# Attention and a routed MoE in one kernel: the last pair's v load, its block sums, and the store of zeros move to other places and queues

**Profile.** How to read it: one execution, slowest core, us unless ns; L and a number is a source line. 1 busy time by engine, 2 the same in 40 slices (tenths; PEclk the granted TensorE clock), 3 DMA queues, 4 the chain that set the end, 5 groups by cost and what they waited for, 6 DMA issues and landing times.

```text
span 209.8 us, 5007 instructions
## 1 busy us (share of the span) xinstructions
PE 187.1 (89%) x1784; PEld 159.5 (76%) x1784; DVE 119.9 (57%) x257; ACT 104.5 (50%) x238; POOL 80.4 (38%) x163
## 2 busy tenths in 40 slices
PE   0587999999999979898899799999999999999960
PEld 0465778787777757687799688899988899998850
DVE  3537997898977995799945690044594005640000
ACT  2356878798776932970534571135492134431110
POOL 6447953857555475500075002145001127100112
PEclk9999999999999995899999999999999999999995
DMA  5799989899897936999999907618420114200111
GB/s 150 192 205 241 233 138 242 161 218 223 172 263 213 279 65 219 333 369 349 405 368 402 357 10 230 273 53 291 157 100 23 40 41 113 82 3 0 50 50 50
DMA packets 35061, 38.62 MB, mean 184 GB/s; under 512 B 20128, under 2 KB 23712, under 8 KB 35040
## 3 DMA queue, kind: packets, MB, share of 16 engines
q1 hardware_dynamic: 33152, 32.44, 55.3%
q0 software_dynamic: 1680, 5.51, 7.4%
q10 hardware_dynamic: 208, 0.39, 0.6%
HBM read 29.68 MB, written 8.65 MB: 183 GB/s over the span
## 4 chain that ended last, share of the span: by engine, by line
PE 59%; DMA 12%; POOL 8%; issue 6%; SPq 5%; DVE 5%; ACT 2%; POOLq 1%; DVEq 0%
PE y_ps L1428 23%; PE h_ps L1394 18%; DMA vn<-in_v 7%; DMA qn<-in_q 5%; PE out_ps L1214 4%; PE prob_ps L1198 2%; PE score_ps L1184 2%; POOL xg L166 2%; PE turn_ps L1154 2%; SPq L352 2%; SPq L351 2%; PE score_ps L1173 2%; PE x_ps L1286 1%; DMA out<-y,scatter_idx 1%; POOL vfold L530 1%
## 5 line engine op out<-in xcount | busy, mean ns | idle before, releaser
L1029 DVE SCALAR_TENSOR_TENSOR h_lo<-h_ps,h_hi 128x384 fp32r<-128x384 f32 x24 | 13.2, 554 | 39.5 <-ACT h_hi L862 39.5
L712 POOL DMA_INDIRECT out<-y,scatter_idx x9 | 9.1, 1007 | 66.4 <-ACT y L871 66.4
L1394 PE MATMUL h_ps<-x_hi,w_hi 128*128 128x384 f32 x96 | 30.7, 340 | 0.8 <-DVE h_lo L1029 0.8
L1394 PE MATMUL h_ps<-x_lo,w_hi 128*128 128x384 f32 x96 | 30.2, 335 | 0.0
L1394 PE MATMUL h_ps<-x_hi,w_lo 128*128 128x384 f32 x96 | 30.1, 336 | 0.0
L1428 PE MATMUL y_ps<-w_hi,h_hi 128*128 128x512 f32 x72 | 28.2, 391 | 0.0
L1428 PE MATMUL y_ps<-w_hi,h_lo 128*128 128x512 f32 x72 | 28.1, 390 | 0.0
L1428 PE MATMUL y_ps<-w_lo,h_hi 128*128 128x512 f32 x72 | 28.1, 390 | 0.0
L775 ACT ACTIVATE prob<-score_ps,nmax 128x118 f32<-128x118 f32 x96 | 25.5, 362 | 3.3 <-DVE nmax L927 3.3
L862 ACT ACTIVATE h_hi<-h_ps 128x384 fp32r<-128x384 f32 x24 | 11.8, 492 | 30.7 <-PE h_ps L1394 30.7
L871 ACT ACTIVATE y<-y_ps,gate_now 128x512 f32<-128x512 f32 x9 | 6.2, 690 | 35.5 <-PE y_ps L1428 35.5
(11 more groups left out here) (187 smaller groups left out, 346.6 us busy)
## 6 DMA issues: line engine op xcount, KB each, us to landing
w_raw<-in_moe_w SPq DMA_DIRECT2D x24, 512.0 KB, 6.3
qn<-in_q SPq DMA_DIRECT2D x8, 384.0 KB, 5.8
vn<-in_v SPq DMA_DIRECT2D x8, 384.0 KB, 5.7
out<-zeros SPq DMA_DIRECT2D x1, 3072.0 KB, 15.8
vwin<-in_v SPq DMA_DIRECT2D x16, 176.0 KB
kn<-in_k SPq DMA_DIRECT2D x7, 384.0 KB, 4.1
x_rows<-x_tok SPq DMA_DIRECT2D x1, 1536.0 KB, 7.1
vwin<-in_v SPq DMA_DIRECT2D x16, 82.5 KB
```

The lines of the kernel that those rows point to most:

```text
L1029: dve.scalar_tensor_tensor(out=h_lo[:, g, :], in0=h_ps[g % 2][:, 0:CAP], scalar=0.0, in1=h_hi[:, g, :].bitcast(F32), op0=ALU.max, op1=ALU. ...
L1394: done = pe.matmul(h_ps[g % 2][:, 0:CAP], a[:, c, g * P:(g + 1) * P], b[:, c, :], start=first and at == 0, stop=last and at == len(order) - 1)
```

**Old kernel.**

| what | value |
|---|---|
| time, median of 3 | 211.52 us (210.96 to 212.25) |
| profiled execution, its own time | 211.55 us |
| its span in the trace | 209.8 us |
| PE busy | 187.1 us, 89% of the span |
| DVE, ACT, POOL busy | 119.9, 104.5, 80.4 us |
| granted TensorE clock, 80 to 90 us | 0.72 |
| the same, 90 to 195 us | 1.00 |
| DMA share, 80 to 90 us; 90 to 120 us | 0.90; 1.03 to 1.05 |
| store of zeros (3072 KB), issue to landing | 15.8 us |

**Reference program.**

```python
# attention: q, k, v are (2, 8, 768, 64), block 32, window 16
k_sum = k.reshape(B, H, nb, block, D).max(axis=3)
v_sum = v.reshape(B, H, nb, block, D).mean(axis=3)
# scores: keys within the window, and all 24 block summaries (+ log(block))
a = softmax(concat([where(mask_l, scale * q @ k.T, -1e9), scale * q @ k_sum.T + log(block)]))
x = (a @ concat([v, v_sum])).transpose(0, 2, 1, 3).reshape(1536, 512)
# mixture of experts: x (1536, 512), 8 experts, F = 1024, capacity = 384
expert_idx = argmax(x @ w_gate)            # gate_w: its softmax probability
disp[e, slot] = x[token]                   # first 384 tokens of each expert
y = relu(disp @ w1) @ w2
out[token] = gate_w * y[expert, slot]      # rows of tokens without a slot are 0
```

**Patch.** The last pair's v is loaded by SyncE right after that pair's q, ahead of the windows of pair 6 and of the early store of x, with the same wait for its buffer. The block sums of the last pair no longer go through `vsum`: ScalarE writes them from PSUM straight into the 12 tiles of `vwin`, in step 13 behind the exponentials of step 14, and GpSimd's copy behind the gather goes. The store of zeros into `out` leaves SyncE's queue, where it stood behind the w2 loads, and is issued from ScalarE's queue behind the fifth group of the first `up`.

```diff
@@ block.sync
                     load_v(sp, p - 1)
                     sp.wait_ge(q_turned, 2 * p - 2)
                     load_q(sp, p)
+                    if p == PAIRS - 1:
+                        sp.wait_ge(v_folded, 3 * p - 5)
+                        load_v(sp, p)
                     if p >= 3:
                         sp.wait_ge(pv_done, 2 * p - 4)
                     load_windows(sp, p - 1)
...
-                sp.wait_ge(v_folded, 3 * PAIRS - 8)
-                load_v(sp, PAIRS - 1)
                 sp.wait_ge(pv_done, STEPS - 4)
                 load_windows(sp, PAIRS - 1)
...
                 for c in range(W2_PARTS):
                     load_w2(sp, e, c)
-                sp.dma_start(out.rearrange("(p z) d -> p z d", p=P), zeros[:].unsqueeze(1).to_broadcast([P, N // P, DM])
-                             ).then_inc(out_zeroed, 16)
                 sp.wait_ge(x_stored, 16 * X_STORES)
@@ block.gpsimd
                 gather(pool, 0, early_token, first_served, TB * P)
-                spread_vsum(PAIRS - 1)
@@ block.scalar
+                def spread_last_vsum():
+                    last = PAIRS - 1
+                    act.wait_ge(vsum_done, last + 1)
+                    act.wait_ge(pv_done, 2 * last - 2)
+                    act.activation(vwin[last % 2][0:SUMS, :, :, 0:D],
+                                   turn_ps[1][0:SUMS, 0:2 * D].rearrange("n (h d) -> n h d", h=2).unsqueeze(1)
+                                   .to_broadcast([SUMS, TILES, 2, D]), ACT.Copy).then_inc(vsum_spread, 1)
...
-                    if half == 1 and pair + 1 < PAIRS:
+                    if half == 1 and pair + 2 < PAIRS:
                         copy_vsum(pair + 1)
...
                         exps(G + 1, 0)
                         exps(G + 1, 1)
+                    if G == STEPS - 3:
+                        spread_last_vsum()
...
                         if g % 2 == 0:
                             split_w2(i, g // 2, again)
+                        if g == 4 and not again:
+                            act.dma_start(out.rearrange("(p z) d -> p z d", p=P),
+                                          zeros[:].unsqueeze(1).to_broadcast([P, N // P, DM])).then_inc(out_zeroed, 16)
@@ block.tensor
                     if G == LAST:
-                        pe.wait_ge(vsum_copied, PAIRS)
+                        pe.wait_ge(vsum_spread, PAIRS)
```

**Effect.** Faster: a run takes 0.81% less time than it did.

| | median | ratio to before |
|---|---|---|
| before, timed beside the changed kernel | 212.64 us (210.96 to 214.30) | 1 |
| changed kernel | 211.09 us (209.63 to 215.42) | 0.9919, 95% interval 0.9889 to 0.9948 |

The kernel is 0.8% faster. The two profiled executions are almost equal, 211.55 and 211.45 us, although the medians are 1.55 us apart. So these two traces are read for what moved, and the times for how much.

The account below looks back on a forecast made before the run. One TensorE chain was taken as the bound, nearly gapless through the last attention pair. Terms of 0.5 us (spread) and 0.3 us (second gather) summed to 0.8 us, from 211.52 to 210.7 us, range 208.9 to 212.0 us.

Parts of the forecast that it names:

- 0.5 us for the spread: Attention step 14: ScalarE's idle time fits the block sums' copy, ending TensorE's 0.55 us wait for GpSimd; counted 0.5 us.
- 0.3 us for the zeros: Second gather: TensorE waits 1.06 us; storing zeros later lets weights come first but meets the gather; estimated 0.3 us.
- the part that was put at nothing: Loading the last v sooner: removes GpSimd's 2.67 us wait before the fold, mostly off the path; step 13 does not move.
- The sum: Whole kernel: 0.5 us at step 14 and 0.3 us at the second gather make 0.8 us, 211.52 to 210.7 us.
- The forecast's strongest way to a slower end: Second gather: zeros on their own queue take its bandwidth, tripling the 1.06 us wait; about 213.1 us; slower 0.14.
- the clock's dip: Attention values: granted clock low between 79.54, where values took 1.57 us, and 86.04, where they took 0.92 us.
- the bonus: Last attention steps: were the granted clock to stay up, about 2 us more would go; one chance in five.

**Why the prediction was right in direction and wrong in its reasons.**

**Main cause.** The changed kernel took 0.9919 of the time before (0.9889 to 0.9948), and the earlier load of the last v makes that gain: alone it gave 0.9908 (0.9869 to 0.9948), against 1.0001 (0.9960 to 1.0041) for the spread of the block sums on ScalarE alone and 0.9987 (0.9947 to 1.0028) for the moved zeros alone. Its way is seen in two traces: that of the early load alone, and that of the moved zeros alone, whose attention code is that of the kernel before. With v early the first expert's gather is issued at 78.71 in place of 79.97 us, TensorE's values of step 14 (its product of probabilities and v) begin at 84.21 in place of 85.47, and VectorE's last routing step at 96.39 in place of 97.65, each 1.26 us sooner; the executions took 211.33 and 212.81 us.

The forecast was 0.4% (211.52 to 210.7 us), all of it from the other two parts, 0.5 us for the spread and 0.3 us for the zeros. Neither was seen by itself, though the intervals cannot exclude gains as small as these. That the range (208.9 to 212.0 us) held the median of 211.09 us is luck: the part that was put at nothing made the gain.

**"Loading v sooner takes 2.67 us off GpSimd, and most of that is off the path, because the early tokens hang on VectorE."** This step failed, for the wait was on the path by two ways. The first is GpSimd's own: behind the fold stand its pick of the first expert, the loads of that choice into registers, and the gather. The chain that ended last in the trace before runs that way:

```profile
78.06 0.19 POOL first_expert L636
...
79.34 0.20 POOL gather_idx L161
...
80.54 0.33 POOL xg L166
```

The tokens were there at 78.93 us, 0.41 us ahead of that copy of the gather's addresses (`gather_idx`); after the change the copy follows the tokens by 0.18 us (77.51 to 77.69).

The second way is VectorE's. The tokens do hang on VectorE, but VectorE hung on GpSimd: its six one-hot instructions (they mark each token's slot, and from them TensorE makes the table of the first expert's tokens, which the gather reads), from 73.66 us on, ran beside the fold of v, from 73.64 us on. Source view of that line, VectorE, 72 to 78 us, before:

```profile
L1001 DVE TENSOR_SCALAR hot<-slots,position x6: 307/414/1362, 73.7 to 76.5; 128x384 bf16<-128x384 int16 x6
```

and after:

```profile
L1012 DVE TENSOR_SCALAR hot<-slots,position x6: 306/310/323, 73.7 to 74.9; 128x384 bf16<-128x384 int16 x6
```

The columns are the shortest, the median and the longest, in ns. Three of the six stood, for 1362, 789 and 504 ns, and each of them ended about 0.1 us after one of the fold's three instructions; the three between took 307 to 323 ns, as they do alone. Together that is 3.20 us against 1.47. The trace before had both numbers: its own second set of one-hot rows, at 99.06 us with GpSimd idle, took 1.47 us. In the changed kernel with the fold put back beside them, v long landed, they took 3.15 us and the early tokens came at 78.78 us, as before (78.74), and not at 77.32. The Trainium skill, "SBUF — State Buffer", section "Who interferes with whom", says that VectorE in its two-port modes and GpSimd share a port pair which one instruction holds to its end, while the other is blocked. The trace agrees in that VectorE waits for whole instructions of GpSimd and is not slowed evenly; in which mode VectorE ran, no run here shows.

To clear one of the two ways would have done little for the gather. With GpSimd's pick moved ahead of the fold in the kernel before, the one-hot rows still slow, it was issued at 80.47 us (80.54 before). With the rows fast but the fold late, GpSimd's own way would still end at about 80.3 us, an estimate from the 80.54 us of the chain above less the 0.26 us by which the fold's own instructions were longer beside VectorE's. The early v clears both, and the gather was issued 1.65 us sooner (80.54 to 78.89).

The w1 loads hang on the same pick and came sooner too. That the change does not need this is shown by a run of the changed kernel with w1 held back: 0.9907 (0.9868 to 0.9946). The pick and with it w1 sooner alone, in the kernel before, gave 0.9944 (0.9908 to 0.9980); by which way stays open, as do the shares when they act together. With the fold beside the one-hot rows and w1 still sooner the changed kernel took 0.9943 (0.9899 to 0.9988), the same part, so how much of the gain is the one-hot rows' is not shown.

**"The values of step 14 wait 0.55 us for GpSimd's spread; ScalarE can take it, and the steps behind keep 0.5 us."** The first half is right: ScalarE's copy took 1.43 us in its idle time, and the wait went. The size was wrong in both ways. The wait was only 0.55 us because TensorE itself was late, at a clock of 0.50 over 80 to 85 us; with the zeros alone moved, the same attention code and the clock up, it was 3.13 us. And almost nothing of it was kept: with the spread alone moved, TensorE waited 2.41 us for the first gather, VectorE's last routing step came at 97.38 us against 97.65 with the zeros alone moved, and the ratio was 1.0001. The sum had left out the first gather. In the trace before, TensorE reached it with no wait, but with little to spare: the last of its rows, issued at 83.46 us, landed 6.9 us later, at 90.4, and TensorE took them up at 90.80.

**What held the gain to 0.8%.** TensorE was 4.0 us sooner in step 14 and lost most of that at this gather, which landed 7.3 to 7.9 us after its issue, while the DMA engines moved 352 GB/s at a share of 0.97 (80 to 90 us). With the 1152 KB store of x, and what stands behind it in SyncE's queue, held until the gather had landed, the gather took 5.6 to 7.1 us, and the kernel 208.44 us, 0.9818 (0.9760 to 0.9876). The Trainium skill, "DMA: Bandwidth & Descriptors", section "Queues, rings and completion order", says that each DMA engine takes turns between the queues that have work for it, packet by packet; the run agrees in that transfers of another queue, taken out of the way, brought the gather in sooner.

**"TensorE waits 1.06 us for the second gather, so zeros stored later are worth 0.3 us."** The wait was put down to the wrong cause. It read "issue", with no releaser named. By its program TensorE waits there for VectorE's gate table (done at 116.46 us before), loads a register and enters the loop over experts. The transposes followed the gate table 1.25 us later before (117.71 - 116.46), 1.38 after, 1.24 with the zeros back on SyncE's queue and 1.47 us with only the zeros moved. The gather was no longer awaited: its last rows had landed at 116.2 us before (109.07 + 7.1), ahead of the gate table, and at 116.0 after (107.50 + 8.5), with the gate table at 116.2. So the later zeros could gain nothing there. The forecast's strongest way to a slower end, a tripled wait for this gather, did not come either: its slowest landing went from 7.9 to 8.5 us. The zeros landed 20.0 us after issue in place of 15.8 and held back the first scatter to 130.98 us (126.42 before), at no cost that the 92.1 us behind show. From VectorE's last routing step to the second expert the traces with moved zeros need 21.2 to 21.4 us (96.39 to 117.58 after the change; the one with w1 held, at the low clock, is left aside), those with the zeros in their old place 21.0 to 21.1 (96.67 to 117.71 before). If anything the move costs 0.1 to 0.3 us; why is not shown.

**"Nothing in the change fills the idle time before the clock's dip, so the bonus has one chance in five."** Its premise was wrong, by the same missed link. The idle time of 0.52 and 0.79 us ahead of the token table was the wait for the fold and for the norm behind the slow one-hot rows; both waits went, and the values of step 13 took 0.94 us in place of 1.57. That the one follows from the other is not shown: in two other traces TensorE had the same two waits, 0.71 and 0.54 us each time, and the values of step 13 took 1.57 us in one (the changed kernel with the fold put back) and 0.94 us in the other (the kernel before with the pick moved ahead). Nor was the bonus kept: the granted clock over 80 to 90 us rose from 0.72 to 0.97, while over 90 to 100 us, behind the waits for the gather, it fell from 1.00 to 0.85, and the last transposes of gathered rows took 1.11 us in place of 0.60.

**What to carry to other kernels.**

Before a wait is called off the path, follow what stands behind it on its own engine, and look at what that engine will run beside: here GpSimd's late fold held its own way to the gather and also fell on VectorE's critical instructions, and a second run of the same instructions elsewhere in the trace had the undisturbed price. After every link that is shortened, name the transfer that meets the chain next and how much it has to spare; a gather that just arrives in time is the next bound. A wait that the profile calls "issue" has no cause until an engine's last release and the sequencer's own work have been ruled out.

**What was not expected of the hardware.**

- Six one-hot instructions of VectorE (128x384, int16 to bf16) took 1.47 us alone and 2.86 to 3.20 us beside a GpSimd fold, every second one standing until an instruction of the fold had ended; the fold's second and third instructions lengthened too, from 0.73 and 0.45 us to 0.86 and 0.58.
- The same gather of 3 x 128 rows landed in 4.3 to 8.3 us after its issue, with other transfers under way in each run.
- The low clock did not vanish with the idle time ahead of step 13. It lay in steps 13 and 14 before, and behind the gather after; with the same attention code in another execution (the zeros alone moved) it lay behind the 3.13 us wait for the spread (0.70 over 85 to 90 us).
